# The burst of value products between the two halves of a tile's turning, in an attention and mixture-of-experts kernel

**Profile.** How to read it: one execution, slowest core, us unless ns; L and a number is a source line. 1 busy time by engine, 2 the same in 40 slices (tenths; PEclk the granted TensorE clock), 3 DMA queues, 4 the chain that set the end, 5 groups by cost and what they waited for, 6 DMA issues and landing times.

```text
span 699.7 us, 10774 instructions
## 1 busy us (share of the span) xinstructions
PE 676.9 (97%) x3642; PEld 525.1 (75%) x3642; DVE 369.0 (53%) x655; ACT 299.9 (43%) x580; POOL 241.0 (34%) x236
## 2 busy tenths in 40 slices
PE   7999999999999999999999999999999999999994
PEld 2767666677767678888888888888885788888883
DVE  5866567567656566477535645544396611333110
ACT  5767477567766743223311233122244322443221
POOL 4887555646650560054007201700001222121111
PEclk9999999999999999999999999999999999999998
DMA  8914134043101320002001100010154631011011
GB/s 283 289 50 113 42 73 114 1 114 88 26 23 35 133 98 1 0 9 113 1 1 60 60 0 0 0 61 1 61 191 155 226 121 60 31 36 42 31 60 50
DMA packets 22247, 49.93 MB, mean 71 GB/s; under 512 B 3312, under 2 KB 5744, under 8 KB 22192
## 3 DMA queue, kind: packets, MB, share of 16 engines
q1 hardware_dynamic: 19184, 41.07, 18.6%
q0 software_dynamic: 2480, 7.87, 3.4%
q10 hardware_dynamic: 528, 0.29, 0.1%
HBM read 42.93 MB, written 6.55 MB: 71 GB/s over the span
## 4 chain that ended last, share of the span: by engine, by line
PE 87%; ACT 3%; DVE 3%; issue 3%; DMA 2%; SPq 1%; POOL 0%; ACTq 0%; POOLq 0%; DVEq 0%
PE ps L1647 9%; PE ps L1590 8%; PE ps L1633 7%; PE ps L1750 6%; PE ps L1788 6%; PE ps L1752 6%; PE ps L1790 6%; PE ps L1751 6%; PE ps L1789 6%; PE ps L1848 3%; PE ps L1850 3%; PE ps L1849 3%; PE ps L1883 3%; PE ps L1881 3%; PE ps L1882 3%
## 5 line engine op out<-in xcount | busy, mean ns | idle before, releaser
L1103 DVE TENSOR_REDUCE neg_max<-ps 128x1 f32<-128x768 f32 x96 | 91.2, 950 | 26.8 <-PE ps L1590 26.7
L872 ACT ACTIVATE relu<-ps 128x512 f32<-128x512 f32 x48 | 28.7, 598 | 166.3 <-PE ps L1752 166.3
L806 ACT ACTIVATE probs<-ps,neg_max 128x768 f32<-128x768 f32 x96 | 87.2, 913 | 3.9 <-DVE neg_max L1103 3.9
L1633 PE MATMUL ps<-cst,probs 128*128 128x128 f32 x576 | 83.4, 276 | 2.9 <-DVE pt L1116 1.3
L818 ACT ACTIVATE pt<-ps 128x384 f32<-128x384 f32 x144 | 66.5, 496 | 34.9 <-PE ps L1633 34.3
L1750 PE MATMUL ps<-xt_hi,wi_hi 128*128 128x512 f32 x192 | 75.7, 394 | 0.0
L1788 PE MATMUL ps<-wo_hi,g_hi 128*128 128x512 f32 x192 | 74.8, 390 | 0.0
L1752 PE MATMUL ps<-xt_hi,wi_lo 128*128 128x512 f32 x192 | 74.8, 389 | 0.0
L1790 PE MATMUL ps<-wo_hi,g_lo 128*128 128x512 f32 x192 | 74.7, 389 | 0.0
L1751 PE MATMUL ps<-xt_lo,wi_hi 128*128 128x512 f32 x192 | 74.7, 389 | 0.0
L1789 PE MATMUL ps<-wo_lo,g_hi 128*128 128x512 f32 x192 | 74.7, 389 | 0.0
(11 more groups left out here) (204 smaller groups left out, 1310.1 us busy)
## 6 DMA issues: line engine op xcount, KB each, us to landing
w_raw<-w SPq DMA_DIRECT2D x16, 512.0 KB, 6.5
raw_q<-qT SPq DMA_DIRECT2D x30, 192.0 KB, 4.5
raw_k<-kT SPq DMA_DIRECT2D x29, 192.0 KB, 3.7
wi_raw<-w_in SPq DMA_DIRECT2D x4, 1024.0 KB, 5.1
wo_raw<-w_out SPq DMA_DIRECT2D x4, 1024.0 KB, 5.0
pair_raw<-kT SPq DMA_DIRECT2D x8, 384.0 KB, 6.6
pair_raw<-qT SPq DMA_DIRECT2D x8, 384.0 KB, 7.5
v_sb<-v SPq DMA_DIRECT2D x16, 192.0 KB, 2.4
```

Source lines behind the costliest of these rows:

```text
L806: nc.scalar.activation(probs[s][:, :], score_bank(s), ACT.Exp, bias=neg_max[:, s:s + 1], accum_out=row_sum[:, c, r, 0:1]).then_inc(exp_don ...
L1103: nc.vector.tensor_reduce(neg_max[:, s:s + 1], score_bank(s), AX, ALU.max, negate=True).then_inc(max_done, 1)
L1633: last_mm = nc.tensor.transpose(unit(tt, h, first, i < EARLY, i - 1 < EARLY)[:, P * u:P * u + P], probs[tt % BUFFERS][:, P * kt:P * kt + P ...
```

**Old kernel.**

| | before |
|---|---|
| device time, median of 3 | 702.67 us (701.44 to 702.92) |
| profiled execution: own time, span | 701.64 us, 699.7 us |
| TensorE matmuls busy | 676.9 us, 97% of the span |
| VectorE / ScalarE / GpSimd busy | 53% / 43% / 34% |
| TensorE in the chain that ended last | 87% |
| value products, all 384 | 65.5 us busy, 5.9 us idle before them |

**Computes.**

```python
mask = q_bucket[:, :, :, None] == k_bucket[:, :, None, :]     # 16 heads, 768 x 768
scores = scale * np.matmul(q, k.transpose(0, 1, 3, 2))
scores = np.where(mask, scores, -1000000000.0)
attn = np.exp(scores - np.max(scores, axis=-1, keepdims=True))
attn = attn / (np.sum(attn, axis=-1, keepdims=True) + 1e-09)
attn_out = np.matmul(attn, v)
```

**Patch.** The burst goes from behind both halves of a tile's turning to between them. It takes the bank in which the second half of the tile before stood, where it took that of the tile's own first half; the second half then takes the bank of the tile's first half, and the first half of the next tile takes the burst's bank once `oT` is copied. ScalarE's order behind a burst is changed with it: the copies go unit by unit, the result is copied out one step earlier, and the exponential three tiles behind the burst's step, which needs the buffer of that step's tile, now waits for a half that is turned behind the burst.

```diff
     for step, c, back in bursts:
+        if tt == step + 1:
+            return None, ((step, 0),)
         if tt == step + 2:
-            return None, ()
+            return (c, back), ((step, 1),)
         if tt == step + 3:
-            return (c, back), (step + 1, step + 2)
-    return None, () if first and tt == 0 else (tt - 1,)
+            return None, tuple((step + n, h) for n in (1, 2) for h in range(2))
+    return None, () if first and tt == 0 else ((tt - 1, 0), (tt - 1, 1))
...
         def value_bank(c):
-            return ps[:, 6 + c, 0:CHUNK]
+            return ps[:, 7 - c, 0:CHUNK]
...
-            done = 0 if first else 1 + (tt > value_step(1, prev_early))
-            done += tt > value_step(0, early)
+            done = 0 if first else 1 + (tt + h > value_step(1, prev_early))
+            done += tt + h > value_step(0, early)
             return ps[:, 6 + (h + done) % 2, 0:HALF]
...
                 product = value_before(i, tt)
-                if product and h == 1:
+                if product and h == 0:
                     pe.wait_ge(oT_done, product[0] * CHUNKS_PER_PAIR + (product[1] + 1))
+                elif value_at(i, tt) and h == 1:
+                    unit_kept(i, tt, 0)
                 elif tt > 0:
-                    unit_kept(i, tt - 1, 1 if product else h)
+                    unit_kept(i, tt - 1, h)
...
-                unit_kept(now, tt, 0)
+                unit_kept(now, tt - 1, 1)
...
                         turn_probs(i, tt, 0, first)
+                        if value_at(i, tt):
+                            times_v(*value_at(i, tt), i, tt)
                         turn_probs(i, tt, 1, first)
-                    if tt == value_step(0, i < EARLY):
-                        times_v(i, 0, i, tt)
-                    if not first and tt == value_step(1, i - 1 < EARLY):
-                        times_v(i - 1, 1, i, tt)
```

More of the change, by code:

```diff
@@ L807, in exp, with keep_unit @@
                                      accum_out=row_sum[:, c, r, 0:1]).then_inc(exp_done, 1)
-            def keep_units(i, tt, first, early, prev_early):
+            def keep_unit(i, tt, h, first, early, prev_early):
+                if h == 1 and tt not in MASK_TILES:
+                    return
                 c, z, j = head_tile(tt, early)
@@ L815, in keep_units @@
                 q = P * (j % CHUNK_TILES)
[L816 to L820, removed]
+                act.wait_ge(units_done, tile_unit(i, tt, h) + 1)
+                nc.scalar.activation(pt[c][z][:, 3 * h:3 * h + 3, q:q + P],
+                                     unit(tt, h, first, early, prev_early).rearrange("p (k q) -> p k q", k=3),
+                                     ACT.Copy).then_inc(units_kept, 1)
             def keep_oT(i, c, first):
@@ L836, in pair @@
                     exp(i, tt, first, early)
-                    result, tiles = acts_behind(tt, first, early, prev_early)
+                    result, units = acts_behind(tt, first, early, prev_early)
                     if result:
@@ L840, in pair @@
                         keep_oT(i - back, c, first or (earlier and back == 1))
-                    for t in tiles:
+                    for t, h in units:
                         if t >= 0:
-                            keep_units(i, t, first, early, prev_early)
+                            keep_unit(i, t, h, first, early, prev_early)
                         else:
-                            keep_units(i - 1, TILES_PER_PAIR + t, earlier, prev_early, prev_early and not earlier)
+                            keep_unit(i - 1, TILES_PER_PAIR + t, h, earlier, prev_early, prev_early and not earlier)
                     if last and tt in FIRST_X_TILES:
@@ L859, in _ @@
             pair(PAIRS - 1, False, False, False, False, True)
-            keep_units(PAIRS - 1, TILES_PER_PAIR - 1, False, False, False)
+            keep_unit(PAIRS - 1, TILES_PER_PAIR - 1, 0, False, False, False)
             def quarter(q, first, last):
@@ L1617, in value_before, with value_at @@
                 return None
+            def value_at(i, tt):
+                if tt == value_step(0, i < EARLY):
+                    return i, 0
+                if i > 0 and tt == value_step(1, i - 1 < EARLY):
+                    return i - 1, 1
+                return None
             def turn_probs(i, tt, h, first):
```

**Outcome.** Run time went down by 1.2%.

The changed kernel takes 695.06 us (median of four, 694.25 to 695.96), the kernel before beside it 702.79 us (701.44 to 706.12): ratio 0.9883, 95% interval 0.9846 to 0.9921, clear of 1.

The account below looks back on a forecast made before the run. The prediction took TensorE to set the attention's pace, with 5.2 us idle before the value products; less a little that stays, 4.8 us come off: 702.7 - 4.8 = 697.9 us, range 696.3 to 701.0.

Parts of the forecast that it names:

- what the path consists of: Attention stage: TensorE sets the pace, its matmul rows leave few gaps; the recurring one, before the value products, totals 5.2 us.
- the sum of 5.2 us less a little: Idle time before the attention's value products: 5.2 us, less a little that stays, so 4.8 us come off the kernel.
- The bursts of the second half of a pair's tiles: Value products at step 1: only 0.13 us go, since the burst will now wait for VectorE's copy.
- ScalarE being late with the copy: Step-7 burst: ScalarE, still in an exponential, copies the first half only from 177.44; TensorE idles 0.50 us before the burst.
- nothing new behind the burst: Behind each burst: nothing added to TensorE; next turning due after 1.34 us, result copy ready after 0.7, ScalarE has room.
- The strongest way to a slower kernel: Behind 16 bursts: moved exponential delays ScalarE's copies, 0.4 us new waits each beyond the saving; kernel 704.3 us; slower: chance 0.05.

**Why the direction was right and the size too small.**

**The main cause.** Before the change TensorE had to wait ahead of each burst of 24 value products until ScalarE had copied out the first half of the tile just turned (transposed, in two halves of three blocks), since the burst took that half's bank. With the burst between the halves and in the bank of an older half, that wait is gone; at six bursts a shorter one for VectorE's copy of the older half is left. That took 7.1 us out of the attention (from the first turning to the last burst 232.19 us before, 225.10 and 225.12 us in two runs after). It was shown by putting that one wait back into the changed kernel: TensorE then waited 12.4 us for ScalarE before 15 bursts, the attention took 236.5 us, and the kernel 709.0 us. The attention is then 4.3 us longer than before the change, since the second half's transposes, 0.30 us a burst, come behind the wait and no longer fall under it.

**Right: what the path consists of.** The prediction said that TensorE sets the pace in the attention, and took what its waits lose straight off the kernel's time. The feed-forward and expert stages behind the last burst took as long as before (450.8 us before, 450.9 and 450.7 us after), so nothing was given back later.

**Wrong: the sum of 5.2 us less a little.** The forecast took the idle time of the matmul rows ahead of the bursts, 5.2 us from 60 to 290 us, for the whole wait, and left 0.4 us of it standing. That term was mis-sized, on both sides: 7.1 us came off, and 1.5 us of idle time stood in the same stretch. The mechanism was right. Four readings show where the size went wrong; they overlap and are not to be added up. The first rests on these rows of the kernel before, a burst's weight loads, and the turning behind the burst, which nothing holds up:

```profile
178.20 0.23 PEld L1647 LDWEIGHTS ps<-pt,v_sb 128*64 128x64 f32 x4 [0.71 <-ACT pt L818]
...
183.06 0.82 PE L1633 MATMUL ps<-cst,probs 128*128 128x128 f32 x6
183.64 0.60 PE L1590 MATMUL ps<-ka,qa 128*128 128x512 f32 x2
```

- Idle time of a matmul row begins only when the modelled end of the matmuls before it has passed. In the kernel before, the six transposes of a turning count as 0.82 us busy, but where nothing waits the next scores start 0.58 us behind their start (183.06 and 183.64). The 0.24 us between are overlap while work follows, and are lost when it doesn't; the row calls them busy either way. So the burst at step 7 (behind tile 7 of a pair) showed 0.50 us idle, while the weight loads of the same burst had waited 0.71, and 0.60 were won. By that a burst is to be sized from start to start: before, it began 1.32 us behind the start of the turning; after, it begins 0.42 us behind, and 0.30 us of transposes follow it: 1.32 - 0.42 - 0.30 = 0.60. Of the 0.50 + 0.24 = 0.74 us that the wait had cost, 0.14 don't come back, since the two halves take 0.42 + 0.30 = 0.72 us apart and 0.58 together.
- The idle time really removed ahead of the bursts was 4.2 us in the whole trace (5.9 before, 1.7 after). Most of the other 2.9 of the 7.1 us had been hidden in busy rows: in the attention the busy time of the same matmuls fell by 2.7 us (223.3 to 220.6).
- The stretch read for the sum began at 60 us. Two bursts lie ahead of it, at 38.85 and 50.14 us; they gave 0.80 us.
- The bursts of the second half of a pair's tiles (chunk 1, at step 1 or 2 of the next pair) were put at 0.13 us each, since they would wait for VectorE's copy. That they wait held for six of the seven; four gave 0.17 to 0.18, the first two 0.25 and 0.26, and the last 0.55, since VectorE's copy didn't hold that one up. With the other bursts (chunk 0) alone moved the attention gained 5.2 us, and moving these too added 1.9.

The Trainium skill, Perfetto Trace Analysis, section "Tensor Engine Instruction (MATMUL, LD_WEIGHTS)", says that a matmul's end in a profile is computed from its size and not observed, and section "Identifying the Most-Contended Engine" that the busy share of matmuls is not a good measure of how close a kernel is to roofline, because pipelined instructions look smaller in the trace. No run here measures the distance to roofline; but that the busy time depends on how matmuls follow each other, this trace shows too: 3642 matmuls were 676.9 us busy before and 674.6 us after.

**Wrong in a detail: ScalarE being late with the copy.** The prediction said that ScalarE was still in an exponential when the half was ready. In the burst at step 7 that it read, ScalarE did come straight from an exponential, and its copy began 0.53 us behind the start of the turning (176.91 and 177.44 us). At step 1 of the next pair it began 0.53 us behind as well (190.95 and 191.48), and there ScalarE had been idle for 0.37 us, waiting for TensorE:

```profile
191.48 0.49 ACT L818 ACTIVATE pt<-ps 128x384 f32<-128x384 f32 x1 [0.37 <-PE ps L1633]
```

So the exponential cost next to nothing at this burst; the wait is the round trip itself, three transposes, signal, a copy of 0.49 to 0.53 us, signal. In the last pair, where ScalarE also rounds the inputs of the next layer, it was late indeed: its copy began 1.01 us behind the turning (232.96 and 233.97 us), idle time there was 1.02 us, and that burst alone gained 1.12.

**Right: nothing new behind the burst.** The strongest way to a slower kernel was that the exponential moved behind the burst delays ScalarE. (Its price, 704.3 us, is the forecast of 697.9 and 16 times 0.4 us, so what it adds is 0.4 us a burst in all; 0.4 beyond what a burst saves would have made 709.1.) The prediction had the next turning 1.34 us behind the burst and the copy of the result ready after 0.7. The turning came sooner, 1.08 us behind the burst at step 7 (the second half's transposes took 0.30 us and not 0.41, the scores 0.78), and there was still room. ScalarE copied the result at 178.34 and was through at 178.83 us, 0.40 ahead of the turning at 179.23 that needs the bank:

```profile
178.34 0.49 ACT L830 ACTIVATE oT<-ps 128x384 f32<-128x384 f32 x1 [2.70 <-PE ps L1660]
178.73 0.90 ACT L808 ACTIVATE probs<-ps,neg_max 128x768 f32<-128x768 f32 x1
```

The time from the scores behind one burst to the next burst's turning changed by 0.05 us or less, but for the last pair, where 0.07 and 0.27 us more were spent. The slack hangs on ScalarE's new order: with the old one in the changed kernel the exponential came ahead of the copy, the next turning began 2.10 instead of 1.08 us behind the burst, TensorE waited 14.6 us in all, and the kernel took 712.8 us.

**What stays open.** By the medians the gain is 7.7 and 7.4 us, by the attention's traces 7.1; the intervals hold all of these. With the wait put back, the four executions without a profile took 1.8 to 3.5 us more than the profiled one. Three of them had a mean granted clock of 0.991 where the profiled one had 0.997; the fourth, at 709.0 us, had 0.998, so the clock is not all of it, and the rest stays open.

**What to carry to other kernels.**

A wait for another engine's copy is priced from start to start, with and without it, since the matmul row's idle time leaves out what the pipeline would have overlapped. The weight loads' row errs to the other side: here the two showed 5.9 and 9.0 us ahead of the bursts, and 7.1 were won. Work that doesn't need the copy can go between the producing half and the waiting one, in a bank that has been copied out already. Whoever moves such a burst has to move the copies on the other engine with it: here the move alone lost 11 us, and with the new order it won 7.

**What the runs showed of the hardware.**

At step 7, the round trip from TensorE to ScalarE and back, three 128x128 fp32 transposes, a copy of 384 columns out of PSUM and the signals, took 1.30 us from the first transpose to the first matmul that waited for it (180.07 to 181.37 us with the wait put back). Without the wait the same matmul came 0.42 us behind the transposes' start. The granted clock was 1.00 in all of the attention in both kernels, at the higher level (2.4 GHz), so none of the 7.1 us between the two traces is the clock's.
